# Exponentials of the attention scores written to SBUF instead of back into PSUM

### What is the reference?

```python
# q, k, v: (2, 8, 768, 64); proj: (64, 6)
q_bucket = sum(((q @ proj) > 0) * powers)        # k_bucket likewise
mask = q_bucket[..., :, None] == k_bucket[..., None, :]
scores = where(mask, scale * q @ k.T, -1e9)
attn = exp(scores - max(scores))
attn = attn / (sum(attn) + 1e-9)
x = (attn @ v)                                   # to (1536, 512)
h = x @ w_in;  g = max(h, 0) + alpha * min(h, 0);  x = g @ w_out
h = x @ w_in2; g = P(h) / (Q(h) + 1e-6);           out = g @ w_out2
```

### Which lines change?

The exponential's output is a new SBUF buffer `p32` (two of 128x768 fp32), one per parity of the chunk. The rounding copy and the subtract read it in place of `ps_s`. The scores of chunk t+2 wait for the exponential of chunk t (`s_exp`), no longer for its subtract (`s_plo`); the wait for the subtract moves to ScalarE, ahead of the exponential that reuses the `p32` buffer.

```diff
+            p32 = [sb(f"p32_{n}", [P, S]) for n in range(2)]
...
                     if due(t - 1):
-                        pe.wait_ge(s_plo, t - 1)
+                        pe.wait_ge(s_exp, t - 1)
...
-                    p32 = ps_s[c % 2][:, :, 0:HALF]
                     act.wait_ge(s_score, t + 1)
-                    nc.scalar.activation(p32, p32, ACT.Exp, scale=float(D) ** -0.5).then_inc(s_exp, 1)
+                    if due(t - 1):
+                        act.wait_ge(s_plo, t - 1)
+                    nc.scalar.activation(halves(p32[c % 2][:]), ps_s[c % 2][:, :, 0:HALF], ACT.Exp,
+                                         scale=float(D) ** -0.5).then_inc(s_exp, 1)
...
-                    nc.scalar.activation(halves(p_hi[c % 3][:]), p32, ACT.Copy).then_inc(s_phi, 1)
+                    nc.scalar.activation(p_hi[c % 3][:], p32[c % 2][:], ACT.Copy).then_inc(s_phi, 1)
...
-                    dve.tensor_tensor(halves(p_lo[c % 3][:]), ps_s[c % 2][:, :, 0:HALF], halves(p_hi[c % 3][:]),
-                                      ALU.subtract).then_inc(s_plo, 1)
+                    dve.tensor_tensor(p_lo[c % 3][:], p32[c % 2][:], p_hi[c % 3][:], ALU.subtract).then_inc(s_plo, 1)
```

### What did one profiled run look like?

One profiled execution on the slowest core, in us unless ns is written; L12 is line 12 of the kernel. 1 busy time (PEld: TensorE's weight loads), 2 busy tenths in 40 slices (PEclk: granted clock), 3 DMA queues, 4 the chain that ended last, 5 costly groups with the idle time before them and its releaser, 6 DMA issues.

```text
span 847.6 us, 11624 instructions
## 1 busy us (share of the span) xinstructions
PE 816.2 (96%) x3740; PEld 651.6 (77%) x3740; DVE 575.8 (68%) x886; ACT 426.7 (50%) x639; POOL 283.7 (33%) x365
## 2 busy tenths in 40 slices
PE   8899999999999799999999999998999999999996
PEld 5577777877778678888888888886788788887884
DVE  5578778787887455445333544359998788879885
ACT  1577768777777711112011210136676666667663
POOL 5366655636545499600000044555600000000000
PEclk9999999999999999999999999999999999999999
DMA  6465664575555243200000012122100100010001
GB/s 161 122 191 150 153 157 128 149 173 142 143 131 122 70 144 121 78 1 1 0 1 1 1 50 75 54 72 74 50 2 0 50 0 0 0 49 2 0 1 49
DMA packets 33988, 60.77 MB, mean 72 GB/s; under 512 B 10016, under 2 KB 12192, under 8 KB 33952
## 3 DMA queue, kind: packets, MB, share of 16 engines
q1 hardware_dynamic: 33952, 60.30, 25.9%
HBM read 29.51 MB, written 3.19 MB: 39 GB/s over the span
## 4 chain that ended last, share of the span: by engine, by line
PE 55%; DVE 6%; ACT 2%; issue 2%; DMA 1%; DVEq 0%; ACTq 0%
PE ps_h L980 28%; PE acc L998 27%; DVE work L1137 1%; DVE num L1141 1%; DVE num L1125 1%; DMA out<-stage 1%; DVE g_lo L1102 1%; DVE work L1131 1%; ACT work L1055 1%; DVE den_q L1118 1%; ACT work L1052 1%; DVE num L1121 0%; DVE x_lo L1150 0%; ACT g_hi L1032 0%; ACT work L1041 0%
## 5 line engine op out<-in xcount | busy, mean ns | idle before, releaser
L1032 ACT ACTIVATE g_hi<-num 128x512 fp32r<-128x512 f32 x96 | 60.9, 634 | 219.2 <-PE acc L998 200.7
L1108 DVE TENSOR_SCALAR num<-ps_h,alpha_sb 128x512 f32<-128x512 f32 x48 | 36.0, 751 | 135.7 <-PE ps_h L980 135.7
L754 DVE TENSOR_REDUCE row_max<-ps_a 128x1 f32<-128x384 f32 x192 | 97.9, 552 | 23.4 <-PE ps_a L411 22.5
L551 ACT ACTIVATE ps_s<-ps_s 128x768 f32<-128x768 f32 x96 | 76.7, 798 | 52.5 <-PE ps_s L446 52.0
L782 DVE TENSOR_TENSOR p_lo<-ps_s,p_hi 128x768 fp32r<-128x768 f32 x96 | 90.8, 946 | 16.6 <-ACT p_hi L555 16.6
L555 ACT ACTIVATE p_hi<-ps_s 128x768 fp32r<-128x768 f32 x96 | 78.0, 812 | 4.6
L1102 DVE TENSOR_TENSOR g_lo<-num,g_hi 128x512 fp32r<-128x512 f32 x96 | 73.6, 767 | 8.1 <-ACT g_hi L1032 1.4
L980 PE MATMUL ps_h<-x_hi,w_late_in_hi 128*128 128x512 f32 (+1 forms) x288 | 79.0, 396 | 0.0
L980 PE MATMUL ps_h<-x_hi,w_late_in_lo 128*128 128x512 f32 (+1 forms) x288 | 78.8, 396 | 0.0
L980 PE MATMUL ps_h<-x_lo,w_late_in_hi 128*128 128x512 f32 (+1 forms) x288 | 78.8, 395 | 0.0
L1040 ACT ACTIVATE den_q<-ps_h,abs_b 128x512 f32<-128x512 f32 x48 | 33.1, 690 | 84.8 <-PE ps_h L980 69.9
(11 more groups left out here) (127 smaller groups left out, 1760.8 us busy)
## 6 DMA issues: line engine op xcount, KB each, us to landing
stage<-in_w_in SPq DMA_DIRECT2D x26, 256.0 KB, 2.8
stage<-in_w_out SPq DMA_DIRECT2D x26, 256.0 KB, 3.1
raw<-in_qk SPq DMA_DIRECT2D x16, 384.0 KB, 3.1
q<-hi SPq DMA_DIRECT2D x32, 192.0 KB
k<-hi SPq DMA_DIRECT2D x32, 192.0 KB
v_raw<-in_v SPq DMA_DIRECT2D x16, 192.0 KB, 3.0
qa<-hi SPq DMA_DIRECT2D x16, 192.0 KB
ka<-hi SPq DMA_DIRECT2D x16, 192.0 KB
```

What stands on the lines that cost most here:

```text
L551: nc.scalar.activation(p32, p32, ACT.Exp, scale=float(D) ** -0.5).then_inc(s_exp, 1)
L754: dve.tensor_reduce(row_max[slot][:, i, c:c + 1], ps_a[:, i, 0:HALF], AX.X, ALU.max).then_inc(s_a_free, 1)
L1032: nc.scalar.activation(g_hi[f % 2][:], num[f % 4][:], ACT.Copy).then_inc(s_ghi, 1)
L1108: dve.tensor_scalar(num[f % 4][:], h, 0.0, alpha_sb[:, f:f + 1], ALU.min, ALU.mult).then_inc(s_step, 1)
```

### How fast was the old version?

| | before |
|---|---|
| median time | 849.61 us |
| the profiled execution | 849.61 us, span 847.6 us |
| mean granted TensorE clock | 0.998 |
| TensorE busy | 816.2 us (96%) |
| VectorE busy | 575.8 us (68%) |
| ScalarE busy | 426.7 us (50%) |
| GpSimd busy | 283.7 us (33%) |

### What was predicted before the run?

The prediction took TensorE as the limit in attention, busy 48.8 to 49.0 of every 50 us. It summed 849.6 - 5 (waits taken back) + 1.5 (new waits) = 846 us, range 841.5 to 854.

### Did it help?

New time over old: 1.0382, so slower.

| | before | after |
|---|---|---|
| median time | 849.63 us (4 runs) | 882.48 us (880.13 to 883.51, 4 runs) |
| ratio, 95% interval | | 1.0382 (1.0364 to 1.0399) |
| span of the profiled execution | 847.6 us | 878.1 us |
| mean granted TensorE clock | 0.998 | 0.981 |
| first product of the feed-forward layers | 296.85 us | 328.82 us |

The kernel is 32.9 us slower. All of it arises in attention: by the timelines the first feed-forward product starts 32.0 us later, and the spans differ by 30.5 us.

What follows compares the result with a forecast made beforehand.

Steps and rivals of the forecast that it cites:

- TensorE pays 7.5 us for the scores' wait, and the change gives back 5.: Attention: scores of chunk t+2 wait for chunk t's subtract, 7.5 us in 22 waits; the change takes 5 us back.
- ScalarE pays almost nothing.: ScalarE's copy in attention: same-size copies take 834 ns from SBUF and 812 ns from PSUM, so almost no cost.
- The subtract will average 1.15 to 1.3 us, and VectorE has room for that.: Subtract L782 in attention: 20 to 35 us more VectorE work over 300 us that has 60 us free.
- The row used for the forecast: A 512-column SBUF subtract: 691 ns with GpSimd idle, 0.92 us beside GpSimd's two-source subtract, which took 1.73 instead of 1.30.
- The operation of 2.05 us that the forecast names: A 768-column VectorE subtract with both sources in SBUF, cited as taking 2.05 us beside GpSimd's two-source subtract.
- about 1 us of slack: TensorE's value products stand behind score products (0.51 + 0.51 us), so a late subtract has about 1 us more before costing.
- New waits, 1 to 2 us in all.: Where a head begins, two chunks have four maxima plus one subtract, 3.15 us against a period of 3.1: some new waits.
- The rival named in the prediction: Nearly every subtract at 2.05 us, VectorE the limit at 57 us per 50, about 875 us; slower overall 0.24.

### Why was the prediction wrong?

**The main cause.** With the exponentials in SBUF, VectorE's subtract reads both sources from SBUF, and then it and GpSimd's two-source operations run one at a time: the kernel takes 882.48 us in place of 849.63. While its first source was in PSUM, all 96 subtracts took 0.89 to 0.96 us, though GpSimd was busy for more than half of that time. With both in SBUF they took 0.89 to 5.30 us, 1.39 on average. Moving only the exponentials, with every wait as before, took 894.16 us against 849.64. With most of GpSimd's two-source work cut away, the change took 841.61 us against 849.07 for the kernel before with the same cuts. The slowdown therefore needs both: the exponentials in SBUF, where the subtract reads two SBUF sources, and GpSimd's load.

The Trainium skill states this in SBUF — State Buffer, section "SBUF: two separate sides": the port pair that VectorE and GpSimd share is an "exclusive lock, not a bandwidth split", taken also by a VectorE operation with two SBUF inputs beside a GpSimd one that reads SBUF. The trace agrees: 23 subtracts of 1.1 to 2.3 us behind one GpSimd operation, 0.95 us without. The Trainium skill has the pair held for one whole instruction; here five subtracts waited through three GpSimd operations that followed without a pause, 5.26 to 5.30 us, and the measurement decides.

**"TensorE pays 7.5 us for the scores' wait, and the change gives back 5."** Right in kind, and a little low. The wait on the subtract was gone from the scores in the trace after, and with GpSimd's work thinned the whole change was worth 7.5 us. The agreement with the 7.5 us of waits is chance: in the thinned kernel before, the scores waited 4.9 us, and their weight loads, which the 4.9 leaves out, 18.1 us for the same subtract. How the gain divides was not taken apart.

**"ScalarE pays almost nothing."** Right: its copy went from 812 to 846 ns. The wait that moved to ScalarE lasted 27.5 us in all, but it is an effect: the moved waits made the kernel faster (882.48 us with them, 894.16 without).

**"The subtract will average 1.15 to 1.3 us, and VectorE has room for that."** This is the step that failed. The mean was only slightly low (1.39 us), and VectorE did have room: it was busy 42 of 50 us. The error was to read the collision as a slowdown spread evenly over all subtracts and to weigh its mean against VectorE's free time. The mean isn't the price: with one pause for GpSimd per pair it was 1.29 us, within the forecast, and the kernel still took 12.1 us more than before; with the exponentials moved and the old waits it was 1.35 us, below the change's 1.39, and the kernel took 11.7 us more than the change. The row used for the forecast, a subtract of 512 columns that took 0.92 us beside GpSimd's 1.73, was a short wait of each for the other. The operation of 2.05 us that the forecast names was a longer one, and the timeline of the kernel before shows it (start, length):

```profile
323.63 1.61 POOL L963 TENSOR_TENSOR w_late_in_lo<-stage,w_late_in_hi 128x512 fp32r<-128x512 f32 x1
324.01 2.05 DVE L1179 TENSOR_TENSOR work<-work 128x768 f32<-128x768 f32 x1
325.20 2.02 POOL L963 TENSOR_TENSOR w_late_out_lo<-stage,w_late_out_hi 128x512 fp32r<-128x512 f32 x1
```

VectorE's operation was dispatched during GpSimd's first, ended 0.82 us after that one's end (325.24), and GpSimd's second took 2.02 us, against 1.28 us for one of the same line at 303.61. What matters is the longest wait against the slack of its consumer. The forecast gave a late subtract about 1 us of slack by adding two lengths of 0.51 us; but these pairs of matmuls overlap and start 0.35 us apart. At the stall that ended at 184.35 us the subtract came 4.3 us late and TensorE idled 4.0, so the slack was 0.3 us. Five subtracts in five pairs came this late while GpSimd ran three operations back to back, and TensorE idled 4.0 us each time, 20.0 us in all.

**"New waits, 1 to 2 us in all."** Besides those 20.0 us the trace has 3.4 us of shorter waits on the subtract, 5.2 on the sum of the values, which stands behind it on VectorE, and 4.7 on the row statistics, whose short GpSimd operations now wait for VectorE (the first of them averaged 0.74 us, before the change 0.20).

**The term that was not in the sum: the clock.** TensorE was never idle for as long as 4 us in attention before, and its clock was 1.00. Behind the stall that ended at 184.35 us the granted clock was 0.50 until about 189.6: eight pairs of matmuls in 5.3 us where they take 2.8 at full clock, 2.5 us lost. Behind all five stalls together TensorE worked some 23 us at 0.50; at the same rate that is an estimated 11 us lost. The clock was not tried by itself, so this share is read from rows, not shown by a run.

**How much the five stalls are.** One wait, which made GpSimd pause once per pair so that the subtract got in, took them away and brought the time from 882.48 to 861.78 us: 20.7 of the 32.9 us, with all work still done. The rows of stall and clock alone would make it 20.0 + 11. Much of the difference can be read in that run's trace: 5.2 us of short waits on the subtract (3.4 in the change), 4.7 on the row maxima (1.3), 6.6 on the row statistics (4.7), and two further stretches of some 3 us at a clock of 0.50, behind waits of only 2.1 and 1.9 us. The remaining 12.1 us over the kernel before are most likely the many short collisions, less the gain; they weren't taken apart further.

**The rival named in the prediction**, that nearly every subtract runs at 2.05 us and VectorE becomes the limit at about 875 us, came near in time by luck and not in kind: the median subtract stayed at 0.95 us and VectorE was not full. Nor do its own numbers give 875: 57 us of VectorE work per 50 us, over the some 260 us in which subtracts run, is about 37 us more, so nearer 885 us.

### What carries over to other kernels?

Before moving a source of a VectorE two-source operation from PSUM to SBUF, look for two-source GpSimd operations in the same stretch. Price it as a wait against the slack of whoever waits for the result: usually for the rest of one GpSimd operation (23 of 28 long subtracts here), and at worst for a run of them without a pause (five waited for three). A mean against free engine time says little. If the move is wanted for another reason, a wait that makes GpSimd pause where the result is urgent can pay (20.7 us here), and an idle of some 4 us on TensorE is to be counted with the slow clock behind it.

### What did the runs show of the hardware?

- A VectorE subtract of 128x768 fp32 takes the same time with one source in PSUM (median 948 ns) and with both in SBUF (950 ns); only its standing against GpSimd changes.
- In five pairs a waiting VectorE subtract was not served between two GpSimd operations that followed without a pause (penalty rows, then the low part of q and k; that, then the low part of x). It was served once GpSimd was made to wait for a semaphore. But a pause isn't always needed: after the low part of x in the same five pairs, after the low part of q and k where the sum of the values followed, and, in the run with the added wait, between the low part of q and k and that of x, a subtract got in though GpSimd's next operation followed at once. Why it was passed over in the five places stays open.
- It works both ways and hits short GpSimd operations most: a sum of 64 columns took 1.06 us beside a subtract where it averaged 0.32 before the change.
- After each of five stalls of 4.0 us TensorE's granted clock stood at 0.50 (1.2 GHz) for a further 3.1 to 6.0 us of work. In the run with the added wait it also fell to 0.50 behind waits of 2.1 and 1.9 us, while behind the same wait of 2.1 us in the change it stayed at 1.00.
